# One accumulation of all eight experts' upward products in a soft mixture of experts, in place of eight

**Profile.** How to read it: one execution, slowest core, us unless ns; L and a number is a source line. 1 busy time by engine, 2 the same in 40 slices (tenths; PEclk the granted TensorE clock), 3 DMA queues, 4 the chain that set the end, 5 groups by cost and what they waited for, 6 DMA issues and landing times.

```text
span 1186.0 us, 14917 instructions
## 1 busy us (share of the span) xinstructions
PE 1143.5 (96%) x5905; PEld 900.0 (76%) x5905; DVE 556.5 (47%) x1049; ACT 387.8 (33%) x1027; POOL 252.0 (21%) x191
## 2 busy tenths in 40 slices
PE   5999998897999999999999999999999999999998
PEld 3776676445788888888888888888888888888887
DVE  4889896436533433353335334433433353335331
ACT  3766674124222323232214223222322232223220
POOL 5676562114011201120202111111201120302000
PEclk9999999897999999999999999999999999999999
DMA  4986631792101100110011020101100110000111
GB/s 130 269 253 225 198 98 44 314 428 83 64 1 71 55 17 1 71 72 1 10 62 71 1 72 1 71 1 71 32 41 1 71 71 1 1 1 19 45 45 54
DMA packets 16213, 92.85 MB, mean 78 GB/s; under 512 B 2352, under 2 KB 2608, under 8 KB 12048
## 3 DMA queue, kind: packets, MB, share of 16 engines
q1 hardware_dynamic: 15136, 77.21, 18.8%
q10 hardware_dynamic: 1008, 14.68, 3.4%
HBM read 87.17 MB, written 4.72 MB: 77 GB/s over the span
## 4 chain that ended last, share of the span: by engine, by line
PE 89%; DVE 7%; issue 2%; ACT 2%; DMA 0%; POOL 0%; SPq 0%; DVEq 0%; ACTq 0%
PE bank L1168 23%; PE bank L1170 22%; PE bank L1169 22%; PE bank L1144 6%; PE bank L891 2%; PE bank L1082 1%; PE bank L934 1%; PE bank L1130 1%; PE bank L1131 1%; PE bank L1049 1%; PE bank L902 1%; DVE stat L731 1%; PE bank L955 1%; PE bank L943 1%; DVE pl L638 1%
## 5 line engine op out<-in xcount | busy, mean ns | idle before, releaser
L1168 PE MATMUL bank<-w_hi,h_hi 128*128 128x512 f32 x1152 | 455.3, 395 | 1.4 <-DVE acc L865 1.4
L1170 PE MATMUL bank<-w_hi,h_lo 128*128 128x512 f32 x1152 | 452.0, 392 | 0.0
L1169 PE MATMUL bank<-w_lo,h_hi 128*128 128x512 f32 x1152 | 449.4, 390 | 0.0
L851 DVE SCALAR_TENSOR_TENSOR h_lo<-bank,h_hi 128x512 fp32r<-128x512 f32 (+1 forms) x320 | 203.7, 637 | 486.7 <-ACT h_hi L607 486.7
L607 ACT ACTIVATE h_hi<-bank 128x512 fp32r<-128x512 f32 (+1 forms) x320 | 177.7, 555 | 590.2 <-PE bank L1144 590.2
L1170 PEld LDWEIGHTS bank<-w_hi,h_lo 128*128 128x128 f32 x1152 | 216.3, 188 | 51.8
L1168 PEld LDWEIGHTS bank<-w_hi,h_hi 128*128 128x128 f32 x1152 | 216.6, 188 | 48.2 <-DVE acc L865 1.9
L1169 PEld LDWEIGHTS bank<-w_lo,h_hi 128*128 128x128 f32 x1152 | 216.7, 188 | 47.6
L473 POOL TENSOR_TENSOR w_lo<-ring,w_hi 128x2048 fp32r<-128x2048 f32 x15 | 69.1, 4608 | 446.3 <-ACT w_hi L577 446.3
L1144 PE MATMUL bank<-cT,tst 128*128 128x512 f32 (+1 forms) x320 | 120.1, 377 | 1.3 <-DVE h_lo L851 1.3
L483 POOL TENSOR_TENSOR w_lo<-ring,w_hi 128x512 fp32r<-128x512 f32 x36 | 54.6, 1540 | 258.4 <-ACT w_hi L615 257.9
(11 more groups left out here) (137 smaller groups left out, 845.3 us busy)
## 6 DMA issues: line engine op xcount, KB each, us to landing
ring<-in_wts SPq DMA_DIRECT2D x25, 2048.0 KB, 8.5
ring<-in_wts ACTq DMA_DIRECT2D x7, 2048.0 KB, 9.8
vwin<-in_vwin SPq DMA_DIRECT2D x16, 336.0 KB, 4.2
qT<-in_q SPq DMA_DIRECT2D x16, 288.0 KB, 3.2
kz<-in_k SPq DMA_DIRECT2D x32, 144.0 KB, 3.9
vraw<-in_vpool SPq DMA_DIRECT2D x16, 288.0 KB
out<-acc SPq DMA_DIRECT2D x18, 256.0 KB, 2.0
mask<-in_mask SPq DMA_DIRECT2D x1, 229.5 KB, 4.1
```

The costliest lines, as they stand in the source:

```text
L851: e.scalar_tensor_tensor(out=h_lo[:, g % 2, f, 0:wd], in0=bank[n % 3][:, 0:wd], scalar=0.0, in1=h_hi[:, g % 2, f, 0:wd], op0=ALU.max, op1= ...
L1168: e.matmul(b[:, :], h_hi[:, g % 2, f, rows_], w2_hi[:, f, :], start=(f == 0), stop=False)
L1169: e.matmul(b[:, :], h_hi[:, g % 2, f, rows_], w2_lo[:, f, :], start=False, stop=False)
L1170: mm = e.matmul(b[:, :], h_lo[:, g % 2, f, rows_], w2_hi[:, f, :], start=False, stop=(f == FT - 1))
```

**Timings so far.**

- median of 3 runs: 1193.93 us (1191.11 to 1201.08)
- profiled execution, its time: 1187.75 us
- profiled execution, its span: 1186.0 us
- TensorE matmul busy: 1143.5 us (96%)
- weight load busy (overlaps): 900.0 us (76%)
- VectorE busy: 556.5 us (47%)
- ScalarE busy: 387.8 us (33%)
- GpSimd busy: 252.0 us (21%)
- HBM read: 87.17 MB
- first upward product of the first mixture starts: 221.66 us
- last downward product of it ends: 265.74 us
- share of TensorE in the chain that ended last: 89%

**Task.**

```python
# first mixture: N, D, E, S_per_e, F = 2304, 512, 8, 4, 1024
logits = x @ phi                                   # 2304 x 32
d = softmax over the rows (axis 0) of logits
slot_input = (d.T @ x).reshape(E, S_per_e, D)      # 4 slots for each expert
for e in range(E):
    h = np.maximum(slot_input[e] @ w1[e], 0.0)     # 4 x 1024
    slot_out[e] = h @ w2[e]                        # 4 x 512
c = softmax over the slots (axis 1) of logits
x2 = c @ slot_out                                  # 2304 x 512
# second mixture: gate probabilities P of x2 @ w_gate, 8 rounds of scaling, then
for e in range(E):
    out += P[:, e:e + 1] * (np.maximum(x2 @ w1b[e], 0.0) @ w2b[e])
```

**Modification.**

`sinT` becomes `sinE`: for each expert a zeroed operand of 32 slot columns in which only the expert's own four are filled, by eight small copies. So the upward products of all experts add up in the same two banks, each slot's row holding its own expert's result. One pair of copies, one round of eight transposes and one pair of reductions follow, then eight small maxima into `hidT`, then the eight downward products. Combine turns 0 to 3 stand behind upward products 4 to 7, turns 4 and 5 behind the transposes. On ScalarE and VectorE the copies of the hidden banks are queued behind the work on turn 3. Units 0 to 7 of the weights are now the eight `w1`, 8 to 15 the eight `w2`.

```diff
--- before.py
+++ after.py
@@ -43,7 +43,7 @@
 W = S // 2
 SOFT, EARLY = 2 * E, 7
 UNIT_SLOT = [2, 3, 4, 5, 6, 0, 1, 7, 8, 9] + [2, 3, 4, 5, 6, 7] + [u % 2 for u in range(SOFT)]
-FIRST_TURN = E - TILES // 4
+HELD = 4
 ITERATIONS = 8
 
 
@@ -234,10 +234,10 @@
     cstat = sb(mid, "cstat", [QT, 2, TILES])
     drec = sb(mid, "drec", [P, 2])
     sel_n = sb(mid, "sel_n", [P, SLOTS])
-    sinT = sb(mid, "sinT", [P, KT, SLOTS])
-    hid_p = sb(mid, "hid_p", [P, 2, 2, BANK])
+    hid_p = sb(mid, "hid_p", [P, 2, BANK])
     hidT = sb(mid, "hidT", [P, E, FT, SLOTS])
-    hid_sum = sb(mid, "hid_sum", [P, 2, FT, SLOTS_E])
+    hid_sum = sb(mid, "hid_sum", [P, FT, SLOTS])
+    sinE = sb(mid, "sinE", [P, E, KT, SLOTS])
     gw = sb(mid, "gw", [P, E], F32R)
     ring3 = sb(mid, "ring3", [P, 3, UNIT])
     mid.close()
@@ -288,7 +288,7 @@
     s_dispexp, s_dsum = sem("s_dispexp"), sem("s_dsum")
 
     s_zero, s_seln, s_sinmm, s_sin = sem("s_zero"), sem("s_seln"), sem("s_sinmm"), sem("s_sin")
-    s_up1, s_up1a, s_up1v = sem("s_hidden"), sem("s_hidden_act"), sem("s_hidden_dve")
+    s_up1, s_upend, s_up1a, s_up1v = sem("s_hidden"), sem("s_hidden_end"), sem("s_hidden_act"), sem("s_hidden_dve")
     s_hT, s_hsum, s_relu, s_down = sem("s_hiddenT"), sem("s_hidden_sum"), sem("s_relu"), sem("s_down")
     s_share, s_eps = sem("s_share"), sem("s_eps")
     s_csub, s_cexp, s_crec = sem("s_csub"), sem("s_cexp"), sem("s_crec")
@@ -383,10 +383,12 @@
         for u in range(EARLY + 3, 4 * E):
             before = max(v for v in range(u) if UNIT_SLOT[v] == UNIT_SLOT[u])
             x_ = before % SOFT // 2
-            if before < SOFT and before % 2 == 0:
-                w.wait_ge(s_up1, 2 * x_ + 2)
+            if before == E - 1:
+                w.wait_ge(s_upend, 2)
+            elif before < E:
+                w.wait_ge(s_up1, before + 1)
             elif before < SOFT:
-                w.wait_ge(s_down, x_ + 1)
+                w.wait_ge(s_down, before - E + 1)
             elif before % 2 == 0:
                 w.wait_ge(s_w1h, 2 * x_ + 2)
                 w.wait_ge(s_w1l, 2 * x_ + 1)
@@ -456,6 +458,7 @@
 
         w.wait_ge(*filled(("sum_slots", B - 1, 0)))
         w.wait_ge(*taken(("sum_weights", B - 1, 0)))
+        e.memset(sinE[:, :, :, :], 0.0).then_inc(s_zero, 1)
         e.memset(hidT[:, :, :, :], 0.0).then_inc(s_zero, 1)
         for g in range(TILES // 4):
             w.wait_ge(s_crec, 1)
@@ -549,24 +552,16 @@
             dispatch(slot)
 
 
-        def expert_copy(e_):
-            w.wait_ge(s_up1, 2 * e_ + 1)
-            if e_ >= 2:
-                w.wait_ge(s_hT, 2 * (e_ - 2) + 2)
-            e.activation(hid_p[:, e_ % 2, 0, :], bank[2][:, :], ACT.Copy).then_inc(s_up1a, 1)
-
         w.wait_ge(*filled(("sum_slots", B - 1, 0)))
         w.wait_ge(*taken(("sum_weights", B - 1, 0)))
-        expert_copy(0)
         w.wait_ge(s_csub, 1)
         e.activation(cmb[:, :, :], cmb[:, :, :], ACT.Exp).then_inc(s_cexp, 1)
-        for e_ in range(E):
-            if e_ + 1 < E:
-                expert_copy(e_ + 1)
-            g = e_ - FIRST_TURN
-            if g >= 0:
-                w.wait_ge(s_cturn, g + 1)
-                e.activation(cT[:, 4 * QT * g:4 * QT * (g + 1)], bank[6 + g % 2][:, 0:4 * QT], ACT.Copy).then_inc(s_cTh, 1)
+        for g in range(TILES // 4):
+            if g == HELD:
+                w.wait_ge(s_upend, 1)
+                e.activation(hid_p[:, 0, :], bank[2][:, :], ACT.Copy).then_inc(s_up1a, 1)
+            w.wait_ge(s_cturn, g + 1)
+            e.activation(cT[:, 4 * QT * g:4 * QT * (g + 1)], bank[6 + g % 2][:, 0:4 * QT], ACT.Copy).then_inc(s_cTh, 1)
 
 
         def w1_high(e_, c):
@@ -764,44 +759,39 @@
         step_done(e.reciprocal(drec[:, 1:2], drec[:, 0:1]))
         e.tensor_scalar(sel_n[:, :], sel[:, :], drec[:, 1:2], None, ALU.mult).then_inc(s_seln, 1)
         w.wait_ge(s_sinmm, 1)
-        e.tensor_copy(sinT[:, :, :], bank[1][:, 0:KT * SLOTS].rearrange("p (k s) -> p k s", k=KT)).then_inc(s_sin, 1)
-
-        def expert_copy(e_):
-            w.wait_ge(s_up1, 2 * e_ + 2)
-            if e_ >= 2:
-                w.wait_ge(s_hT, 2 * (e_ - 2) + 2)
-            e.tensor_copy(hid_p[:, e_ % 2, 1, :], bank[3][:, :]).then_inc(s_up1v, 1)
-
-        expert_copy(0)
+        w.wait_ge(s_zero, 1)
+        for e_ in range(E):
+            own = slice(SLOTS_E * e_, SLOTS_E * (e_ + 1))
+            e.tensor_copy(sinE[:, e_, :, own], bank[1][:, 0:KT * SLOTS].rearrange(
+                "p (k s) -> p k s", k=KT)[:, :, own]).then_inc(s_sin, 1)
+
         e.memset(share[:, :], float(E) / N).then_inc(s_share, 1)
         e.memset(prob[:, 0:TT, E:E + 1], EPS).then_inc(s_eps, 1)
         e.memset(prob[:, TT:TT + 1, :], EPS / P).then_inc(s_eps, 1)
         step_done(e.tensor_reduce(cstat[:, 0, :], logit[:, :, :], AX.X, ALU.max))
         e.tensor_tensor(cmb[:, :, :], logit[:, :, :], cstat[:, 0, :].unsqueeze(2).broadcast_to([QT, TILES, SLOTS]),
                         ALU.subtract).then_inc(s_csub, 1)
-        for e_ in range(E):
-            if e_ + 1 < E:
-                expert_copy(e_ + 1)
-            for c in range(2):
-                w.wait_ge(s_hT, 2 * e_ + c + 1)
-                e.tensor_reduce(
-                    hid_sum[:, e_ % 2, 4 * c:4 * (c + 1), :],
-                    bank[4 * c][:, :].rearrange("p (f j s) -> p f s j", f=FT // 2, j=4)[:, :, SLOTS_E * e_:SLOTS_E * (e_ + 1), :],
-                    AX.X, ALU.add).then_inc(s_hsum, 1)
-            w.wait_ge(s_hsum, 2 * e_ + 2)
-            w.wait_ge(s_zero, 1)
-            e.tensor_scalar(hidT[:, e_, :, SLOTS_E * e_:SLOTS_E * (e_ + 1)], hid_sum[:, e_ % 2, :, :], 0.0, None,
-                            ALU.max).then_inc(s_relu, 1)
-            if e_ == 0:
-                w.wait_ge(s_cexp, 1)
-                step_done(e.tensor_reduce(cstat[:, 0, :], cmb[:, :, :], AX.X, ALU.add))
-                step_done(e.tensor_scalar(cstat[:, 0, :], cstat[:, 0, :], EPS, None, ALU.add))
-                e.reciprocal(cstat[:, 1, :], cstat[:, 0, :]).then_inc(s_crec, 1)
-            g = e_ - FIRST_TURN
-            if g >= 0:
-                cols, rr = slice(4 * QT * g, 4 * QT * (g + 1)), slice(SLOTS, 2 * SLOTS)
-                w.wait_ge(s_cTh, g + 1)
-                e.tensor_tensor(cT[rr, cols], bank[6 + g % 2][rr, 0:4 * QT], cT[rr, cols], ALU.subtract).then_inc(s_cT, 1)
+        w.wait_ge(s_cexp, 1)
+        step_done(e.tensor_reduce(cstat[:, 0, :], cmb[:, :, :], AX.X, ALU.add))
+        step_done(e.tensor_scalar(cstat[:, 0, :], cstat[:, 0, :], EPS, None, ALU.add))
+        e.reciprocal(cstat[:, 1, :], cstat[:, 0, :]).then_inc(s_crec, 1)
+        for g in range(TILES // 4):
+            if g == HELD:
+                w.wait_ge(s_upend, 2)
+                e.tensor_copy(hid_p[:, 1, :], bank[3][:, :]).then_inc(s_up1v, 1)
+                for c in range(2):
+                    w.wait_ge(s_hT, c + 1)
+                    e.tensor_reduce(hid_sum[:, 4 * c:4 * (c + 1), :],
+                                    bank[4 * c][:, :].rearrange("p (f j s) -> p f s j", f=FT // 2, j=4),
+                                    AX.X, ALU.add).then_inc(s_hsum, 1)
+                w.wait_ge(s_hsum, 2)
+                w.wait_ge(s_zero, 2)
+                for e_ in range(E):
+                    own = slice(SLOTS_E * e_, SLOTS_E * (e_ + 1))
+                    e.tensor_scalar(hidT[:, e_, :, own], hid_sum[:, :, own], 0.0, None, ALU.max).then_inc(s_relu, 1)
+            cols, rr = slice(4 * QT * g, 4 * QT * (g + 1)), slice(SLOTS, 2 * SLOTS)
+            w.wait_ge(s_cTh, g + 1)
+            e.tensor_tensor(cT[rr, cols], bank[6 + g % 2][rr, 0:4 * QT], cT[rr, cols], ALU.subtract).then_inc(s_cT, 1)
 
 
         w.wait_ge(s_sth, 1)
@@ -1036,47 +1026,47 @@
             if kt == KT - 1:
                 mm.then_inc(s_sinmm, 1)
 
-        def expert_up(e_):
-            wt = w1_of(2 * e_)
-            w.wait_ge(s_sin, 1)
-            w.wait_ge(*loaded(2 * e_))
+        def combine_turn(g):
+            w.wait_ge(s_cmb4, g + 1)
+            if g >= 2:
+                w.wait_ge(s_cT, g - 1)
+            for j in range(4):
+                mm = e.transpose(bank[6 + g % 2][:, QT * j:QT * (j + 1)],
+                                 cmb4[:, g % 3, j, :, :].rearrange("p j s -> p (j s)"), ident[0:QT, 0:QT])
+                if j == 3:
+                    mm.then_inc(s_cturn, 1)
+
+
+        for e_ in range(E):
+            wt = w1_of(e_)
+            w.wait_ge(s_sin, e_ + 1)
+            w.wait_ge(*loaded(e_))
             for c in range(2):
-                if e_ and c == 0:
-                    w.wait_ge(s_up1a, e_)
-                elif e_:
-                    w.wait_ge(s_up1v, e_)
                 for kt in range(KT):
-                    mm = e.matmul(bank[2 + c][SLOTS * kt:SLOTS * (kt + 1), :], sinT[:, kt, :],
-                                  wt[:, kt, BANK * c:BANK * (c + 1)], start=True, stop=True, tile_position=(0, SLOTS * kt))
-                    if kt == KT - 1:
```

(48 more changed lines are left out.)

**Effect.** Faster: a run takes 0.5% less time than it did.

The median of 20 runs is 1190.38 us (1182.33 to 1196.53), against 1197.27 us (1188.92 to 1201.21) for 20 runs of the kernel before beside them. The ratio is 0.995, with a 95% interval of 0.9931 to 0.997: the change gains 6.0 us, between 3.6 and 8.3. A second comparison, 12 runs on another occasion, gave 0.9976 (0.9944 to 1.0008), 2.9 us. Executions of either kernel scatter by 12 to 14 us. One part of this shows in the traces, ahead of the change: in the profiled execution of the changed kernel (1194.28 us, span 1192.5) TensorE's granted clock is 0.50 from 195 to 210 us, where the trace of the kernel before has 1.00, and its first upward product starts at 230.95 us, before at 221.66. So the two traces are compared from that product on.

What follows compares the result with a forecast made beforehand. It took TensorE's own queue to bound the first mixture: 10.9 us off for rounds, 2.0 and about 2.5 given back, 1.4 off, a gain near 8 us; forecast 1187 us, range 1181 to 1193.

Steps and rivals of the forecast that it cites:

- The sum on TensorE: First mixture, first upward to last downward product: 10.9 less, 2.0 and about 2.5 back, 1.4 less, a gain near 8 us.
- four turns of the combine weights: Between upward products: turns until now hidden behind the handover to VectorE stand open, four times 0.5, so 2.0 us added.
- a longer handover of about 4 us: Between upward and downward products: about 4 us pass without a product, against 1.6, giving back about 2.5 us.
- The reduction of 512 columns: On VectorE in the one handover left: done twice, estimated by the copy of the hidden half at 0.7 us each.
- The 1.4 us: First rounds of the first mixture: some earlier waits vanish, 1.4 us less.
- The term that was mis-sized is the transfers: Weight loading: eight units of 4.8 us each follow from 226 us; the last downward weights land near 255 us.
- transfers cap the gain at about 8 us rather than spoil it: Weight loading at the stage's end: last downward weights land just when needed, so about 8 us of gain remains possible.
- half clock again for 1 to 2 us: TensorE after the handover: the new gap without products may bring half clock once more, costing 1 to 2 us.

**Why the prediction was right in its time and wrong about where the transfers cap it.**

The forecast was 1187 us with a range of 1181 to 1193, within 1% of the kernel before. Measured were 1190.38 us, and a ratio of 0.995 (0.9931 to 0.997), a gain of 6.0 us. The forecast counted from a median of 1193.93 us of three runs, so it stands for a gain of 6.9 us; the kernel before took 1197.27 us beside the changed one.

**Main cause.** A round is one expert's eight transposes with the handover to VectorE and back. Seven of eight rounds left TensorE's path, and all upward products stand ahead of all downward ones, which frees the weight buffers early. TensorE's own path through the stage, from the first upward product to the last downward one, thereby falls from 44.1 to 36.0 us. Of these 8.1 us the stage keeps 4.3 and 3.4 (39.8 and 40.7 us in two traces), because the bound moved to the weight transfers: the last downward product waits 3.0 us for its weights in both traces. A run that only halved six of the transfers shows it: the wait vanished, the stage took 36.0 us, and the median fell by 8.4 us, to 1186.38 from 1194.73 (by the ratios 5.1 us). A run with seven rounds of transposes put back as idle work shows it from the other side: 3.2 to 4.1 us more in the stage, and not the 7.9 us that they cost where nothing hides them. With the rounds back the stage takes 43.9 us, against 44.1 before the change, so what the stage gained came from the rounds. The kernel with them took 0.9993 of the time before (0.9962 to 1.0024) beside 0.9976 (0.9944 to 1.0008) for the changed one; the timed runs alone do not separate these two.

**The sum on TensorE held.** The prediction took off 10.9 us for the rounds, added 2.0 for four turns of the combine weights (four small transposes each) that now stand open and 2.5 for a longer handover of about 4 us, and took off 1.4 for waits of the first rounds, for a gain near 8. The turns took 4 times 0.48. The handover took 4.0 us in the changed kernel. The reduction of 512 columns, estimated by a copy at 0.7, took 0.692 each. The 1.4 us stand in none of the rows shown with it; the timeline before has waits of 1.01 and 0.53 us in the first two rounds against 0.20 in later ones, which is 1.1. With the transfers out of the way the stage was 36.0 us, 8.1 below the kernel before.

**The term that was mis-sized is the transfers.** The prediction started a stream of 2 MB weight units at 226 us on the time axis of the kernel before, gave each 4.8 us, and so had the last downward weights, the sixth unit, land at 255 us, 33.3 us after the first upward product, just in time. In the two traces they came 37.2 and 37.0 us after it. Two things make up the 3.8 us.

The stream begins later: in the changed kernel's window from 235 to 239 us the rate averages 270 GB/s against 430 in full flow, which puts the start (an estimate) at 236.5 us, 5.5 us into the stage, where the prediction had 4.3. Most of this was misread and not changed: in the kernel before the slice from 225 to 228 us moved 164 GB/s of 437, which puts the start there at 226.9 us, 5.2 us in.

And six units do not land after six times 4.8 us but 31.6 us after that start, in which 430 GB/s move 13.6 MB, six and a half units. The sixth is complete only when part of the next has already come. In the changed kernel no run separated the two transfers, but one trace shows the late end of a unit bare. In the kernel before with seven rounds left out and the new order of units, nothing was queued behind the weights of the seventh downward product for a while: the DMA moved 422 GB/s from 254 to 258 us and only 132 from 258 to 260.6, and that product started at 260.72, after a wait for its weights. Why the last part of a unit comes slowly stays open. The Trainium skill, "DMA: Bandwidth & Descriptors", section "Queues, rings and completion order", says that a transfer is split over up to 16 rings, that its data descriptors hold no barrier and that completion does not follow the order of issue. The late sixth landing fits that, but no run here shows the rings.

**So "transfers cap the gain at about 8 us rather than spoil it" failed.** They cap the stage's gain at about 4 us, in the one trace at 4.3 and in the other at 3.4. The cap also cuts against intuition on what was taken out. With seven rounds left out of the kernel before, and its order of products and units kept, the kernel took 0.9997 of the time before (0.9971 to 1.0023): TensorE then waited 3.9 us for the eighth upward weights, with 9.0 us of work behind them. With the new order of units (all eight `w1`, then all eight `w2`) on top it was 1.0014 (0.9986 to 1.0042): the last unit's buffer was still being read. The new order alone made the kernel 0.58% slower, 6.9 us. Only the changed kernel has both, few rounds and the upward buffers free 18 us into the stage.

**The clock.** The prediction held it possible that the handover, 4 us without a product, brings half clock again for 1 to 2 us. It did not: the seven downward products right behind it took 1.77 us each, and the granted clock of the windows there is 1.00. TensorE was not idle in the handover: eight transposes and two turns stand in it, and the longest stretch without work is 1.07 us. The drop came after the wait for weights, about 3 us without any instruction on TensorE, where the last product took 2.5 and 3.5 us in place of 1.8.

**What stays open.** The traces of the changed kernel are 2.8 and 1.1 us shorter than before from the first upward product to the end, the timed runs 6.0 and 2.9 us, with intervals of 2.3 and 3.8 us on either side. In front of the stage one instruction adds +0.9 and -0.9 us (last section). The sum of the first trace, 3.7 us, lies just inside the interval of the timed gain, 3.6 to 8.3 us. One trace does not give a timed difference: the kernel before with seven rounds left out and the new order of units has the same 961.6 us in its trace as the changed kernel and was timed at 1.0014. Whether the traced executions are typical was not settled. Parts behind the stage vary between traces by up to 2 us (909.4 to 911.7) with the state of the clock there. So the forecast of 1187 us came out nearer than its reasons deserve: about half of the stage's gain that it counted on is there, and the range of 12 us was as wide as the scatter of the executions. That the time fell inside it is in part luck.

**What to carry to other kernels.**

When work is taken off the engine that bounds a stage, find the stream that runs beside it and compute when its last unit lands, from the moment the first buffer comes free. If that is close to the new end, the gain stops there, and what counts is how little work stands behind the last unit and how early each buffer is released. Adding idle work and halving the bytes are two cheap runs that tell which side binds. Here the landing came 3.8 us later than start and rate gave: read the start closely, and leave room for the slow end of a unit.

**What the runs showed of the hardware that was not expected.**

By its times, a small VectorE instruction was held up by GpSimd's zeroing, for as long as that ran. The timeline of the kernel before (start us, length us, engine, line):

```profile
217.47 1.80 POOL L459 MEMSET hidT<- 128x2048 f32 x1 [20.14 <-DVE slot_stat L698]
217.77 1.54 DVE L765 TENSOR_SCALAR sel_n<-sel,drec 128x32 f32<-128x32 f32 x1
```

The same in the changed kernel, where the new operand is zeroed first:

```profile
227.72 0.95 POOL L461 MEMSET sinE<- 128x1024 f32 x1 [25.21 <-DVE slot_stat L693]
228.02 0.69 DVE L760 TENSOR_SCALAR sel_n<-sel,drec 128x32 f32<-128x32 f32 x1
228.61 1.84 POOL L462 MEMSET hidT<- 128x2048 f32 x1
```

And in its second trace:

```profile
231.11 0.95 POOL L461 MEMSET sinE<- 128x1024 f32 x1 [25.35 <-DVE slot_stat L693]
231.41 2.42 DVE L760 TENSOR_SCALAR sel_n<-sel,drec 128x32 f32<-128x32 f32 x1
232.00 1.80 POOL L462 MEMSET hidT<- 128x2048 f32 x1
```

The instruction works on 32 columns and ends each time with a memset: at 219.31 (memset to 219.27), at 228.71 (to 228.67), at 233.83 (to 233.80). In the changed kernel it got in between the two memsets once and had to sit through both the other time, on the path of TensorE: 0.69 or 2.42 us for the same work. The changed kernel with halved transfers and the one with added rounds had 0.69 too; the kernel before and its three variants had 1.54 in all four traces. The Trainium skill, "SBUF — State Buffer", section "Who interferes with whom", says that VectorE in a two-port mode and GpSimd share a pair of ports, and that the later one is blocked for the whole of the other's instruction. The traces agree with the block; whether this instruction runs in such a mode they do not show. No run moved the memsets, so the cause is read from the times alone.
